# Row gathers spread over the last stage of a routed expert kernel, with row scaling and the last weight splits moved

**Profiler page.** The page is one execution under the profiler, slowest core; times in us unless marked ns, Lnnn a source line. Parts: engine busy times, 40 slices in busy tenths (PEclk is TensorE's granted clock), DMA queues, the critical chain, the costliest instruction groups (busy, mean ns, idle before and its releaser), DMA issues.

```text
span 1063.1 us, 29314 instructions
## 1 busy us (share of the span) xinstructions
PE 913.9 (86%) x10418; PEld 677.2 (64%) x10418; DVE 661.4 (62%) x1587; ACT 477.9 (45%) x1076; POOL 298.2 (28%) x773
## 2 busy tenths in 40 slices
PE   3249889889888888829899999998799999999998
PEld 2238788778777777728777777776545454545544
DVE  5337678778778777647897988976642424343322
ACT  3124455556656554425855737443532322223222
POOL 4645456786767772410000000004210000000000
PEclk9999899999989999959999999999799999999999
DMA  6366656555434344039626638386510000000000
GB/s 158 75 171 178 160 132 137 122 126 127 98 76 88 71 84 103 32 111 301 236 91 214 249 121 269 116 258 225 200 46 31 1 30 1 30 0 30 15 15 30
DMA packets 214231, 121.13 MB, mean 114 GB/s; under 512 B 161585, under 2 KB 199473, under 8 KB 214097
## 3 DMA queue, kind: packets, MB, share of 16 engines
q1 hardware_dynamic: 135792, 66.84, 21.9%
q10 hardware_dynamic: 75232, 43.07, 15.0%
q0 software_dynamic: 3072, 9.44, 2.8%
HBM read 69.63 MB, written 26.87 MB: 91 GB/s over the span
## 4 chain that ended last, share of the span: by engine, by line
PE 47%; DVE 13%; POOL 11%; issue 10%; SPq 6%; DMA 5%; ACT 3%; DVEq 3%; another core or an unknown queue 1%; ACTq 0%; POOLq 0%
PE psum L1648 20%; PE psum L1667 7%; PE psum L1583 4%; PE psum L1596 4%; POOL arena L720 4%; POOL arena L717 4%; DMA arena<-blocks 3%; SPq L650 3%; SPq L631 3%; DVE arena L1153 3%; DVE arena L1234 2%; DVE arena L1246 2%; DVE arena L1224 2%; DVEq L1239 1%; DVEq L1231 1%
## 5 line engine op out<-in xcount | busy, mean ns | idle before, releaser
L1648 PE MATMUL psum<-arena 128*128 128x512 f16 x972 | 212.8, 380 | 0.4 <-DVE arena L1296 0.4
L1648 PEld LDWEIGHTS psum<-arena 128*128 128x128 f16 x972 | 95.0, 98 | 113.2 <-DVE arena L1296 1.1
L1583 PE MATMUL psum<-arena 128*128 128x128 f16 x2232 | 150.2, 223 | 11.1 <-issue 5.4
L1583 PEld LDWEIGHTS psum<-arena 128*128 128x128 f16 x2232 | 136.2, 100 | 31.3 <-issue 12.5
L1596 PE MATMUL psum<-arena 128*128 x744 | 145.0, 332 | 10.3 <-DVE arena L1224 8.5
L1341 DVE SCALAR_TENSOR_TENSOR arena<-psum,arena 128x512 f32<-128x512 f32 x36 | 27.0, 751 | 146.4 <-PE psum L1648 146.4
L789 POOL DMA_INDIRECT arena<-y_sorted,arena x24 | 23.0, 959 | 289.3 <-PE psum L1583 257.2
L1596 PEld LDWEIGHTS psum<-arena 128*128 128x128 f16 x744 | 69.5, 99 | 45.7 <-issue 15.6
L967 ACT ACTIVATE arena<-psum 128x256 f16<-128x256 f32 x124 | 47.2, 381 | 100.3 <-PE psum L1583 87.9
L1436 PE MATMUL psum<-arena 128*128 128x64 f16 x576 | 57.2, 201 | 30.5 <-ACT arena L854 30.5
L1153 DVE SCALAR_TENSOR_TENSOR arena<-arena 128x384 f16<-128x384 f32 x128 | 75.4, 631 | 3.6 <-ACT arena L813 3.3
(11 more groups left out here) (232 smaller groups left out, 1844.5 us busy)
## 6 DMA issues: line engine op xcount, KB each, us to landing
arena<-arena SPq DMA_DIRECT2D x58, 384.0 KB, 3.6
arena<-in_moe_w_dram ACTq DMA_DIRECT2D x57, 384.0 KB, 4.1
arena<-inverses SPq DMA_DIRECT2D x24, 512.0 KB, 6.4
arena<-in_moe_w_dram SPq DMA_DIRECT2D x16, 384.0 KB, 4.6
y_sorted<-arena ACTq DMA_DIRECT2D x31, 192.0 KB, 4.6
x_sorted<-arena SPq DMA_DIRECT2D x7, 768.0 KB, 6.5
arena<-in_k_dram SPq DMA_DIRECT2D x24, 192.0 KB, 3.6
arena<-in_v_dram ACTq DMA_DIRECT2D x24, 192.0 KB, 3.8
```

The lines of the kernel that those rows point to most:

```text
L1583: last = nc.tensor.matmul(psum[:, n % 2, fc * P:fc * P + P], w1[:, at:at + P], xT16[:, s, y, kc * P:kc * P + P], start=(i == 0), stop=(i = ...
L1648: last = nc.tensor.matmul(psum[:, 2 + 3 * (f % 2) + m, :], up_weight(w, m, kc, f), x16[:, par, kc, x, :], start=(i == 0), stop=(i == len(t ...
```

**Old kernel.**

| | us |
|---|---|
| median of 3 runs | 1061.59 |
| lowest and highest | 1060.79, 1066.9 |
| the profiled execution | 1064.94 |
| its span, first to last instruction | 1063.1 |
| TensorE's mean granted clock, as a share | 0.966 |

**Task.**

```
y_t   = q_t . state
state = state + beta_t * k_t (v_t - state . k_t)
```

```
logits = x @ w_gate + modality_bias[modality_id];  e = argmax(logits)
out[row] = gate * (relu(x @ w1[e]) @ w2[e])          # 384 -> 1024 -> 384
```

```
h   = maximum(maximum(x @ w1, x @ w2), x @ w3)       # 384 -> 768
out = h @ w_out                                      # 768 -> 384
```

**Change tried.**

- The gathers of group 0 start as before. Those of groups 1 to 5 now wait for the very last hidden product, and those of groups 2 to 5 also for the first output product of the group two before theirs. ScalarE's squares wait for the 64 landings of their own group each, where groups 2 to 5 had waited for all of the last 16 gathers together.
- Group 0's rows are squared in slots 22 and 23 (before 24 and 25), the factors made by VectorE in slot 24 (before 26), and the rows scaled by ScalarE, two in slot 25 and two in slot 26 (before all four by VectorE in slot 26). The later groups' rows are scaled by VectorE as before.
- The first nine weight pieces are split in slots 19 to 27 as before. The three pieces of w_out are split behind slot 30, ahead of the last stage's first group.
- In the fourth quarter VectorE copies w1 for slots up to 16 (before 20), and SyncE's DMA from slot 17 on.

```
-            return [s - 19] if 19 <= s < NM + 19 else []
+            return [s - 19] if 19 <= s < 3 * KC + 19 else []
...
-        ROWS_SUMMED, ROWS_SCALED, TURNED = (24, 25), 26, 27
+        ROWS_SUMMED, ROWS_FACTORED, ROWS_SCALED, TURNED = (22, 23), 24, (25, 26), 27
...
-        LAST_BY_DVE = [13, 13, 13, 20]
+        LAST_BY_DVE = [13, 13, 13, 16]
...
-                    pool.wait_ge(h_mm, NSLOT * (NQ - 1) + B * (c + 1))
+                    pool.wait_ge(h_mm, NSLOT * (NQ - 1) + B if c == 0 else NSLOT * NQ)
                     pool.wait_ge(ysort_in[c], 16 * (SY[c + 1] - SY[c]))
+                    if c >= 2:
+                        pool.wait_ge(o_mm, B * (c - 2) + 1)
...
-                    act.wait_ge(gath_in[min(c, 2) if isinstance(c, int) else 2],
-                                16 * B * (1 if isinstance(c, int) and c < 2 else NC - 2))
+                    if isinstance(c, int) and c < 2:
+                        act.wait_ge(gath_in[c], 16 * B)
+                    else:
+                        act.wait_ge(gath_in[2], (c - 1) * (16 * B))
...
+            def scale_rows(n):
+                act.wait_ge(rscale_ok, 3)
+                for b in (2 * n, 2 * n + 1):
+                    last = nc.scalar.activation(x2[:, b, :], x2[:, b, :], ACT.Copy, scale=rscale[:, 0, b:b + 1])
+                if n == 1:
+                    last.then_inc(sc_ok, 1)
...
+                        if s in ROWS_SCALED:
+                            scale_rows(ROWS_SCALED.index(s))
...
+            for i in range(3 * KC, NM):
+                m2_split_high(i)
...
-                for b in range(B):
-                    ...
-                last.then_inc(sc_ok, 1)
+                if not first:
+                    for b in range(B):
+                        ...
+                    last.then_inc(sc_ok, 1)
...
-                        if s == ROWS_SCALED:
+                        if s == ROWS_FACTORED:
                             scale(0, 0)
...
+            for i in range(3 * KC, NM):
+                m2_split_low(i)
```

More of the change, by code:

```diff
@@ L1284, in scale @@
                 need(dve, tr_mm, c * KC)
-                for b in range(B):
-                    tile = x2[:, bass.ds(c * B + b, 1), :].rearrange("p a w -> p (a w)")
-                    last = nc.vector.tensor_scalar(tile if first else xsc[:, b, :], tile, rscale[:, par, b:b + 1], None, ALU.mult)
-                last.then_inc(sc_ok, 1)
+                if not first:
+                    for b in range(B):
+                        tile = x2[:, bass.ds(c * B + b, 1), :].rearrange("p a w -> p (a w)")
+                        last = nc.vector.tensor_scalar(xsc[:, b, :], tile, rscale[:, par, b:b + 1], None, ALU.mult)
+                    last.then_inc(sc_ok, 1)
                 nc.vector.tensor_scalar(oscale[:, par], oscale[:, par], minv[:, 3:4], minv[:, 4:5], ALU.mult, ALU.mult).then_inc(rscale_ok, 1)
```

**Forecast.** Waits and lower clock from five gather bursts in the expert stage were taken to cost nearly all the 18.75 us winnable. Terms -11.25 - 0.8 - 0.5 + 1.5 + 0.5 = -10.55 took 1061.59 to 1051.0 us, range 1044 to 1060.

**Outcome.** Run time went down by 1.2%.

Four runs of the kernel after lie between 1047.62 and 1052.3 us, with a median of 1051.53. Four runs of the kernel before, one added since, have a median of 1063.41. The ratio is 0.988 (95% interval 0.9847 to 0.9913), and the medians are 11.9 us apart. Forecast were 1051.0 us, a range of 1044 to 1060, and 0.46 for faster by over 1%.

A forecast was written before the change was run, and what follows sets the result against it.

The forecast's parts named there:

- the 39.45: Fourth quarter, slots 15 to 30: forecast length in us, from a 31.95 base plus added costs, giving -11.25 us.
- The hold, 2.3 us: Expert-stage slots: a burst of gathers withholds TensorE's completions from the other engines for about 2.3 us.
- The price, 3.9 us: Expert-stage slots: each burst costs 2.3 us of withheld completions plus 1.6 us for TensorE's lower clock.
- The scaling, 0.5 on ScalarE and 0.5 for the factors: Slots 15 to 30: four row scalings moved to ScalarE add 0.5 us, factors staying on VectorE another 0.5.
- Stores, 0.5, and the copies of w1, 0: Slots 15 to 30: stores of sorted rows add 0.5 us; four w1 copies moved to SyncE's queue add 0.
- The three split pieces, 0: After the last slot: pieces covered by two rounds, 0, at worst +3 us; T is the last stage's start.
- Group 1's burst, +1.5: Start of the last stage: burst waiting for the last hidden matmul costs +1.5 us, between 0 and +3.9.
- Groups 2 to 5, +0.5: Last stage: bursts waiting for the first output two groups before cost 0 to 1 us each, +0.5 together.
- the first rival: Last stage: gathers land after their group asks, 31 us in all, 1082 us; chance 0.06.
- The second rival: Expert-stage slots: SyncE's copies with stores of sorted rows cause the waits, not gathers; 1060 to 1068 us; chance 0.15.
- The third: Start of the last stage: group 1's burst costs 3.9 us and the three split pieces 3; 1056.7 us; chance 0.05.
- The fourth: Bursts standing alone are nearly free, so group 0's and group 1's cost nothing more; 1046 us; chance 0.06.

The follow-up runs named there:

- plain copies: Kernel before with its 24 indirect gathers replaced by plain DMAs of 128 consecutive sorted rows, same points and queue; one run, 1051.79 us against 1064.02.
- narrow gathers: Kernel before with its 24 gathers fetching 64 bytes a row instead of 1536; one run, 1060.42 us against 1064.02.
- quiet queues: Kernel before with gathers and stores of sorted rows at 64 bytes a row, fourth-quarter w1 copies all by VectorE; one run, 1059.64 us against 1062.81.
- its repetition: The kernel after unchanged, run once more on one chip beside the version with group 0's gathers issued apart; ratio 0.9871 to the kernel before, median 1047.12 us.
- the gathers spread: Kernel after with group 0's four gathers issued one at a time over slots 15 to 21; ratio 0.9812 to the kernel before, and 0.9848 when run again.
- one burst more in the slots: Kernel after with group 1's four gathers started after slot 20's hidden product instead of after the last; ratio 0.9891 to the kernel before.

**Why the prediction was right.**

**The bound, and the stretch that could be won.** Right. The gain lies in slots 15 to 30 of the fourth quarter: forecast 39.45 us, measured 38.65, and 35.76 in another execution. Moving the gathers alone gives it; moving them back takes it away. One of the signs came out less cleanly: the forecast had one ReLU wait over 2 us, and there are three, of which two are not holds but what follows one.

**How the 39.45 came about.** In part by luck. The base of 31.95 us, 2.13 a slot, was 2.3 too high: where nothing special happens, from 728 to 734 us, a slot takes 1.98, so 29.7 for fifteen. The burst was too low by 1.5 in this execution (below), and the smaller terms were off by up to 0.5 each way. The errors went against each other. The working also charged the whole 18.75 us of the kernel before to five bursts, although transposes, squares, scalings and stores were in the same stretch, and then counted those (3.6) on top for the kernel after. So its 11.25 is only 2.8 for each of the four bursts taken out, not the 3.9 that it names, and 2.8 is what the runs bear out.

**What a burst does.** The row of events was right, a hold and then a spell at the lower clock. One clause was wrong: "among the other transfers of this stage". The copies, the narrow gathers and the quiet queues show that neither the burst's own bytes nor anybody else's are needed, only the issue of indirect gathers. The clause did no harm to the sum, since it was used only to doubt whether group 1's burst would be free, which it was.

**The hold, 2.3 us.** Right for the one hold that it was read from. Taken the same way, from the end of TensorE's product to the ReLU, the five of the kernel before are 2.4, 2.0, 3.5, 2.7 and 2.6 us, the one of the kernel after is 3.5 and that of its repetition 2.3.

**The price, 3.9 us.** Too high as a mean, which is 2.6 to 3.1 by the four comparisons over several bursts (13.1 over five, 12.45, 12.05 and 10.6 over four), and too exact for one burst. From the ReLU at 714.50 (slot 15) to the one at 727.86 (slot 19) the kernel after takes 13.36 us, 5.4 over four slots of 1.98. In its repetition it was 2.2 (717.07 to 727.19), with no spell at the lower clock. Of the 3.2 us between the two, 1.2 is the longer hold, and 1.7 is half of the 3.4 us that TensorE was busy at the lower clock.

**The row squares, 1.2.** The slots with the squares came to 2.46 and 2.24 us (733.85 to 736.31 to 738.55), 0.74 over two of 1.98. Too high by 0.5.

**The scaling, 0.5 on ScalarE and 0.5 for the factors.** Too small. The groups by line from 714.5 to 756 us (busy us, mean ns, idle before) show why:

```profile
L941 ACT ACTIVATE arena<-arena 128x384 f32<-128x384 f32 x4 | 2.2, 600 | 0.0
...
L935 ACT ACTIVATE psum<-arena 128x384 f32<-128x384 f32 x4 | 1.9, 486 | 0.1
```

A scaled pass in place, SBUF to SBUF, took 0.60 us; I had bounded it by 0.48, the square of the same rows with PSUM as its output. The ReLUs of slots 25 to 28, at 740.18, 743.10, 746.60 and 748.00, are 7.8 us apart where three slots are 5.9: 1.9 us. The slot before them was 0.35 shorter than 1.98, so 1.5 in all, for 1.0 forecast.

**The transposes, 0.9.** The last two slots came to 5.13 us, 1.2 over two of 1.98.

**Stores, 0.5, and the copies of w1, 0.** Not separated. The slots from 728 to 734 us, with split, store and SyncE's copy, ran at 1.98 to 2.03, so both are near 0 there. Beside the gathers it is otherwise, as the forecast feared and did not count: a copy of w1 that took 6.55 us kept TensorE waiting 0.25 us in the repetition of the kernel after, and the one of 6.85 us cost 2.02 with the gathers spread.

**The three split pieces, 0.** Right, and the margin somewhat wider than worked out. ScalarE's first and last piece, and the first copy of a round behind them:

```profile
757.04 0.94 ACT L920 ACTIVATE arena<-arena 128x768 f16<-128x768 f32 x1 [1.90 <-issue]
...
760.56 0.94 ACT L920 ACTIVATE arena<-arena 128x768 f16<-128x768 f32 x1 [0.82 <-DVE arena L1285]
761.40 0.67 ACT L1021 ACTIVATE arena<-psum,arena 128x512 f32<-128x512 f32 x1
```

and VectorE's scaling of group 1's rows:

```profile
765.04 1.41 DVE L1304 TENSOR_SCALAR arena<-arena 128x384 f32<-128x384 f32 x4
```

With T at 755.92, the copy began at T+5.5 (forecast 6.3) and the scaling ended at T+10.5 (11.5). TensorE asked at T+11.8. Cover 1.3 us. The two gains at the seam, -0.8 and -0.5, came as -0.7 and -0.4. The second is not shown to come from the moved splits: the first two rounds took 11.83 us with plain copies too, where no split had moved, and 12.54 with the splits moved alone, where the granted clock was 0.70 from 771 to 775 us. They go by the clock at which the stage begins.

**Group 1's burst, +1.5.** It cost nothing: the last stage began 2.79 us behind the last ReLU in each of the four executions of kernels with both the moved splits and this burst (the kernel after, its repetition, and the two with group 0 spread), and TensorE's chain has no gap behind it. With one burst more in the slots, where group 1's gathers were long done, the same 2.79 and 11.83 us came.

**Groups 2 to 5, +0.5.** Nothing either, though the hold is there. ScalarE's evictions of group 0's outputs in the kernel after, and the next group's first square:

```profile
795.43 0.58 ACT L1036 ACTIVATE arena<-psum,arena 128x384 f32<-128x384 f32 x1 [1.54 <-PE psum L1685]
798.29 0.58 ACT L1036 ACTIVATE arena<-psum,arena 128x384 f32<-128x384 f32 x1 [2.28 <-PE psum L1685]
801.81 0.58 ACT L1036 ACTIVATE arena<-psum,arena 128x384 f32<-128x384 f32 x1 [2.94 <-PE psum L1685]
804.14 0.58 ACT L1036 ACTIVATE arena<-psum,arena 128x384 f32<-128x384 f32 x1 [1.75 <-PE psum L1685]
806.17 0.69 ACT L1021 ACTIVATE arena<-psum,arena 128x512 f32<-128x512 f32 x1 [1.45 <-PE psum L1666]
806.76 0.51 ACT L935 ACTIVATE arena<-arena 128x384 f32 x1
```

The burst began at 796.13. The third eviction comes 3.52 us after the second, not 2.9, and waited 2.94 us instead of 2.3: 0.6 us of hold. It came 5.68 us behind the burst, where the wait in the slots ended 5.75 behind its own, so it may be the end of the same hold, met by a product that finished late in it; no run shows this. The largest of the four bursts' delays is 0.8 us, and in the repetition the first of them had none (2.92). TensorE needs the second eviction, not the third, for its fourth output, and loses nothing. The square at 806.76 follows its copy at once, so the gathered rows were there: the first rival, late landings, did not occur, and the burst of group 1 ran beside VectorE's splits without its rows coming late. By the rule of the Trainium skill's page "SBUF — State Buffer", section "Who interferes with whom", scalings on VectorE could have delayed the later bursts; no run here shows such a delay. The order was not put to the test either: the last gather of group 2 was issued by 800.84 us and the first scaling after it began at 811.33. The prediction's own reading was too strong as well: in the kernel before VectorE's scaling began at 780.72, as the issue of the last burst ended (780.68), and ran beside its transfers only.

**The second rival**, waits from SyncE's copies and the stores, is excluded: with next to nothing of either, in the quiet queues, they stay, and with both, in the plain copies, they are gone. It had a part of the truth all the same: the one long wait with the gathers spread is a late copy of SyncE's. **The third**, the seam, did not come: 0 for its 3.9 and 3. **The fourth**, bursts nearly free where one stands alone, holds for group 1's and not for group 0's.

**The rest.** The sum came to -10.55. By the measured terms of this one execution it is 12.05 + 0.7 + 0.4 = 13.2. The medians moved by 11.9, which is within the variation of the bursts. That 1051.53 lies so near 1051.0 is luck too: the median of the kernel before had moved from 1061.59 to 1063.41 with its fourth run.

What stays open is how a burst of indirect gathers holds TensorE's completions for 2 to 4 us, why four gathers apart do not, and why at most 0.8 us of it is seen in the last stage. No run tells this.

**What to carry to other kernels.**

Lay a timeline of the engine that issues gathers beside that of an engine which waits for matmuls: waits that end at a like distance behind every burst point to a cause that the chain of waits calls only "issue" or "remote". Then set each wait beside the end of the product waited for. If the two are 0.04 us apart, the completion was not held, and the producer itself was late: one wait of 4.00 us here was a late copy of weights. Put bursts of indirect DMAs where TensorE has long runs with results that nobody asks for soon, and only as early as their rows are needed; finished far ahead they gained nothing and cost about 3 us each. Before work is spread over other engines to relieve a slot, test the move alone: the two such parts that were tried here changed nothing that runs could show.

**What the runs showed of the hardware that was not expected.**

- A burst of four indirect gathers issued by GpSimd held TensorE's completions in the slots for 2.0 to 4.1 us, and did so at 8 GB/s of traffic as at 213. Plain DMAs of the same bytes from the same queue didn't (0.04 us at most), nor did four gathers issued some 2 to 8 us apart (0.04 and 0.41 us at most).
- A DMA copy of 384 KB whose median was 3.2 us before took 6.6 and 6.9 us beside group 0's gathers, in two executions.
- The same burst cost 5.4 us in an execution that had 3.4 us at 1.2 GHz behind it, and 2.2 us in one that had not.
- A scaled copy of 128x384 fp32 in place took ScalarE 0.60 us, a square of the same rows into PSUM 0.48 us.
- The attention ahead of the expert stage, which no kernel touched, ended up to 10.6 us apart between executions (471.2 to 481.8 us), nearly as much as the whole gain.
